# A top-32 attention with two feed-forward blocks on one core: the mask becomes one parametric relu on ScalarE, loads move to SyncE, and the splitting of the weight pieces is shared between VectorE and GpSimd

## The edit

The penalty tile and GpSimd's subtraction go: ScalarE applies one Prelu in place (slope 1 above the threshold, 2^63 below), takes the exponentials right behind it, and GpSimd only sets threshold minus maximum, one element in a partition. The high half of the probabilities, the inverse of their sum, the transposing DMAs and the product with v follow one slot sooner, and the feed-forward units begin at slot 4 instead of 5. All the early loads are issued by SyncE: w_in in four parts in slots 3 to 6, w2 in two in slots 9 and 10, the rest in its start. The product of w3 with the output matrix is spread over slots 2 to 20. Of each weight piece's low half VectorE makes the first quarter, and GpSimd the other three quarters, with two instructions (a scaling in place, a subtraction).

Left out below are semaphores, waits that follow from the counts (w_in_loaded 16 * KD, pieces_lowered), and the buffer that the first sums of v are written to.

```diff
-PENALTY = float(2 ** 60)
+STEEP = float(2 ** 63)
...
-FIRST_UNIT_SLOT = 5
+FIRST_UNIT_SLOT = 4
...
-WPROD_FIRST = 7
+PRODUCTS_IN_SLOT = {2: 2, 3: 2, 4: 2, 5: 2, 6: 2, 7: 2, 8: 1, 9: 2, 11: 2, 12: 2, 13: 1, 14: 2, 15: 1, 16: 2, 17: 2,
+                    18: 1, 19: 2, 20: 2}
+PRODUCT_SLOTS = [slot for slot, n in PRODUCTS_IN_SLOT.items() for _ in range(n)]
+assert len(PRODUCT_SLOTS) == 4 * WBLK
+PRODUCT_COPIES = {PRODUCT_SLOTS[4 * i + 3] + 1: i for i in range(WBLK)}
+W_IN_LOADS = {3: 0, 4: 1, 5: 2, 6: 3}
+W2_LOADS = {9: 0, 10: 1}
...
-FIRST_V_SUM_SLOT, FIRST_V_BOUND_SLOT = 0, 3
-FIRST_V_SPLIT_SLOTS = (5, 7)
-MAGNITUDE_SLOTS = {7: 0, 8: 1, 9: 2, 10: 3, 12: 4, 13: 5, 14: 6, 15: 7}
+FIRST_V_SUM_SLOT, FIRST_V_BOUND_SLOT = 3, 5
+FIRST_V_SPLIT_SLOTS = (6, 9)
+MAGNITUDE_SLOTS = {7: 0, 8: 1, 10: 2, 11: 3, 12: 4, 13: 5, 14: 6, 15: 7}
 SUM_PEAKS = [12, 13, 4, 5, 6, 7, 14, 15]
-W_IN_SCALE_SLOT, AB_SCALE_SLOT = 17, 18
-W3O_SCALE_SLOT = 26
-W_OUT_LOAD_SLOTS = {23: 0, 24: 1, 25: 2, 26: 3}
-W_OUT_SUM_SLOTS = {29: 0, 31: 1, 33: 2, 35: 3}
-W_OUT_SCALE_SLOT = 37
-SPLIT_SLOTS = {first + i: number + i for first, number, n in ((19, 0, 8), (27, 8, 4), (32, 12, 8), (41, 20, 8))
+W_IN_SCALE_SLOT, AB_SCALE_SLOT = 16, 18
+W3O_SCALE_SLOT = 25
+W_OUT_LOAD_SLOTS = {22: 0, 23: 1, 24: 2, 25: 3}
+W_OUT_SUM_SLOTS = {28: 0, 30: 1, 32: 2, 34: 3}
+W_OUT_SCALE_SLOT = 36
+SPLIT_SLOTS = {first + i: number + i for first, number, n in ((18, 0, 8), (26, 8, 4), (31, 12, 8), (40, 20, 8))
                for i in range(n)}
-FIRST_LOAD_SLOT = 45
+FIRST_LOAD_SLOT = 44
...
-    for late in (5, 6):
+    for late in (4, 5):
         t = Tile(slot - late)
-        if t.exists() and t.ends_pair() and late == (6 if t.pair() % PAIRS == 0 else 5):
+        if t.exists() and t.ends_pair() and late == (5 if t.pair() % PAIRS == 0 and t.chunk > 0 else 4):
...
+    def early(a, i):
+        if i < STORED:
+            return a[:, :, 0, :]
+        return a[:, 0:PIECE // KD]
+    def late(a, i):
+        if i < STORED:
+            return a[:, :, 1:KD, :]
+        return a[:, PIECE // KD:PIECE]
+    def pieces_lowered(n):
+        return 2 * n
...
+            def load_w_in(k):
+                sp.dma_start(w_in_whole[:, k, :], w_in_d[k * P:(k + 1) * P, :]).then_inc(w_in_loaded, 16)
+            def load_w3(half):
+                cols = slice(half * FF2 // 2, (half + 1) * FF2 // 2)
+                sp.dma_start(w3t[:, :, cols], w3t_d.rearrange("(j p) i -> p j i", p=P)[:, :, cols]).then_inc(w3_loaded[half], 16)
+            def see_second(n, first, last):
+                if n == 1:
+                    sp.wait_ge(magnitudes_set, 2)
+                sp.dma_start(weight2[:, first:last, :],
+                             (w1_d, w2_d)[n][first * P:last * P, :].rearrange("(k p) n -> p k n", p=P)).then_inc(w1_seen, 16)
...
+                sp.dma_start(wo2[:, :, :], wo2_d.rearrange("(j p) n -> p j n", p=P)).then_inc(w3_loaded[0], 16)
+                load_w3(0)
                 sp.wait_ge(zeros_set, 2)
                 load_v(0)
+                load_w3(1)
                 load_q(0, 1)
                 load_k(0, 1)
+                see_second(0, 0, KD)
...
-                send_probs(Tile(slot - 4))
-                done = slot - WPROD_FIRST - 2
-                if 0 <= done < 2 * WBLK and done % 2 == 0:
-                    store_w3o(done // 2)
+                for u in units_in(slot - 1):
+                    if u.second and not (u.c == NCHUNK - 1 and u.number + 6 >= SECOND):
+                        load_ahead(u)
+                if slot in W_IN_LOADS:
+                    load_w_in(W_IN_LOADS[slot])
+                if slot in W2_LOADS:
+                    half = W2_LOADS[slot]
+                    see_second(1, 2 * half, 2 * half + 2)
                 if slot in SPLIT_SLOTS:
                     load_piece(SPLIT_SLOTS[slot])
+                send_probs(Tile(slot - 3))
+                if slot - 1 in PRODUCT_COPIES:
+                    store_w3o(PRODUCT_COPIES[slot - 1])
...
-                for u in units_in(slot):
-                    if u.second and not (u.c == NCHUNK - 1 and u.number + 6 >= SECOND):
-                        load_ahead(u)
...
+                for u in units[:1]:
+                    unit(u)
...
-                for u in units[:1]:
-                    unit(u)
-                if 0 <= product < 2 * WBLK:
-                    weight_product(2 * product)
                 for u in units[1:]:
                     unit(u)
-                if 0 <= product < 2 * WBLK:
-                    weight_product(2 * product + 1)
+                for u, product_slot in enumerate(PRODUCT_SLOTS):
+                    if product_slot == slot:
+                        weight_product(u)
...
-            def load_w_in():
-                act.dma_start(w_in_whole[:, :, :], w_in_d.rearrange("(k p) n -> p k n", p=P)).then_inc(w_in_loaded, 16)
-            def see_second(n):
-                if n == 1:
-                    act.wait_ge(magnitudes_set, 2)
-                act.dma_start(weight2[:, :, :], (w1_d, w2_d)[n].rearrange("(k p) n -> p k n", p=P)).then_inc(w1_seen, 16)
-            def load_w3(half):
-                cols = slice(half * FF2 // 2, (half + 1) * FF2 // 2)
-                act.dma_start(w3t[:, :, cols], w3t_d.rearrange("(j p) i -> p j i", p=P)[:, :, cols]).then_inc(w3_loaded[half], 16)
-            def start_loads():
-                act.wait_ge(q_loaded[0], 32)
-                act.wait_ge(k_loaded[0], 16)
-                act.dma_start(wo2[:, :, :], wo2_d.rearrange("(j p) n -> p j n", p=P)).then_inc(w3_loaded[0], 16)
-                load_w3(0)
-                load_w3(1)
-                see_second(0)
-                load_w_in()
...
-            def set_edges(t):
+            def set_threshold(t):
...
-                act.activation(thr[:, r:r + 1], top[:, r, TOP_K - 1:TOP_K], ACT.Copy, scale=PENALTY
+                act.activation(lowered[:, r:r + 1], top[:, r, TOP_K - 1:TOP_K], ACT.Copy, scale=-SCALE
                                ).then_inc(threshold_set, 1)
-                act.activation(negm[:, r:r + 1], top[:, r, 0:1], ACT.Copy, scale=-SCALE).then_inc(maximum_set, 1)
-            def penalise(t):
+            def mask(t):
...
-                wait(act, masked_done, t.n)
                 r = t.ring(4)
-                act.activation(pen[:, :], sc[:, t.ring(RING), :], ACT.Relu,
-                               bias=thr[:, r:r + 1], scale=-PENALTY).then_inc(pen_done, 1)
+                row = sc[:, t.ring(RING), :]
+                act.activation(row, row, ACT.Prelu, bias=lowered[:, r:r + 1], scale=SCALE, alpha=STEEP
+                               ).then_inc(masked_done, 1)
...
-                act.activation(row, row, ACT.Exp, bias=negm[:, r:r + 1],
-                               scale=SCALE, accum_out=total[:, r:r + 1]).then_inc(exp_done, 1)
+                act.activation(row, row, ACT.Exp, bias=above[:, r:r + 1],
+                               accum_out=total[:, r:r + 1]).then_inc(exp_done, 1)
...
-                    act.wait_ge(w_in_loaded, 16)
+                    act.wait_ge(w_in_loaded, 16 * KD)
                     src = w_in_whole[:, :, 512 * (i - 2):512 * (i - 1)]
                 else:
-                    act.wait_ge(w1_seen, 16 if i < 2 else 32)
+                    act.wait_ge(w1_seen, 16 if i < 2 else 48)
...
-                if slot == 9:
-                    see_second(1)
-                set_edges(Tile(slot - 2))
-                penalise(Tile(slot - 2))
+                set_threshold(Tile(slot - 2))
                 for u in before[-1:]:
                     evacuate(u)
-                for u in before[:-2]:
+                mask(Tile(slot - 2))
+                exponentials(Tile(slot - 2))
+                copy_scores(Tile(slot + 2))
+                for u in before[:-1]:
                     high_gate(u)
-                copy_scores(Tile(slot + 2))
-                for b, j in V_SUMS.get(slot, ()):
-                    sum_v(b, j, Tile(slot - 3))
-                high_probs(Tile(slot - 3))
                 ready = weighed_in(slot)
-                for u in before[-2:-1]:
-                    high_gate(u)
-                exponentials(Tile(slot - 2))
                 if ready is not None:
                     high_xt(ready)
+                for b, j in V_SUMS.get(slot, ()):
+                    sum_v(b, j, Tile(slot - 2))
+                high_probs(Tile(slot - 2))
...
+                if slot in SPLIT_SLOTS:
+                    high_piece(SPLIT_SLOTS[slot])
                 if slot in MAGNITUDE_SLOTS:
                     set_magnitudes(MAGNITUDE_SLOTS[slot])
-                if slot in SPLIT_SLOTS:
-                    high_piece(SPLIT_SLOTS[slot])
-                done = slot - WPROD_FIRST
-                if 0 <= done < 2 * WBLK and done % 2 == 1:
-                    i = done // 2
+                if slot in PRODUCT_COPIES:
+                    i = PRODUCT_COPIES[slot]
...
```

(55 more changed lines are left out.)

## The program it belongs to

```python
# q, k, v: (4, 8, 576, 64), so 2304 tokens of width 512; float32
scores = scale * np.matmul(q, k.transpose(0, 1, 3, 2))
kth = np.partition(scores, -32, axis=-1)[..., -32:-31]
scores = np.where(scores >= kth, scores, -1000000000.0)
scores = scores - np.max(scores, axis=-1, keepdims=True)
attn = np.exp(scores)
attn = attn / (np.sum(attn, axis=-1, keepdims=True) + 1e-09)
x = np.matmul(attn, v)                       # then heads side by side: (2304, 512)
h = x @ w_in                                 # (512, 2048)
x = (h * (1.0 / (1.0 + np.exp(-1.702 * h)))) @ w_out          # (2048, 512)
a, b = x @ w1, x @ w2                        # (512, 1024) each
out = (a * b @ w3) @ w_out2                  # (1024, 1024), (1024, 512)
```

## Baseline

| | before |
|---|---|
| median of 3 runs | 1083.38 us (1082.99 to 1087.78) |
| the profiled execution | 1087.76 us, its span 1086.0 us |
| PE (TensorE matmul) busy | 951.4 us, 88% |
| DVE (VectorE) busy | 894.4 us, 82% |
| ACT (ScalarE) busy | 712.5 us, 66% |
| POOL (GpSimd) busy | 690.3 us, 64% |
| penalty subtraction on POOL, 144 times | 203.0 us, 1409 ns each |
| chain that ended last | PE 46%, DVE 28%, issue 10%, POOL 6%, DMA 4%, ACT 4% |

### Its profile

One profiled execution on the slowest core, in us unless ns is written; L12 is line 12 of the kernel. 1 busy time (PEld: TensorE's weight loads), 2 busy tenths in 40 slices (PEclk: granted clock), 3 DMA queues, 4 the chain that ended last, 5 costly groups with the idle time before them and its releaser, 6 DMA issues.

```text
span 1086.0 us, 22149 instructions
## 1 busy us (share of the span) xinstructions
PE 951.4 (88%) x7672; PEld 650.2 (60%) x7676; DVE 894.4 (82%) x1984; ACT 712.5 (66%) x1606; POOL 690.3 (64%) x770
## 2 busy tenths in 40 slices
PE   0358897877679899999989999999899999999988
PEld 0123344555445577667756776777577767777767
DVE  0987989999999999989999899999999999431010
ACT  0587767578676767866787578767875787443122
POOL 0365565556579876977788669867896699623001
PEclk9989998889888999999999999999999999999999
DMA  9836459977448756585637575856475637534154
GB/s 296 313 63 163 96 144 249 324 213 178 101 110 200 199 110 150 118 217 122 148 74 175 113 150 113 239 117 146 73 189 105 151 72 177 99 97 125 32 157 140
DMA packets 252112, 164.52 MB, mean 151 GB/s; under 512 B 195936, under 2 KB 208224, under 8 KB 251488
## 3 DMA queue, kind: packets, MB, share of 16 engines
q1 hardware_dynamic: 247296, 148.42, 56.8%
q10 hardware_dynamic: 4704, 14.68, 3.6%
HBM read 102.76 MB, written 13.11 MB: 107 GB/s over the span
## 4 chain that ended last, share of the span: by engine, by line
PE 46%; DVE 28%; issue 10%; POOL 6%; DMA 4%; ACT 4%; ACTq 2%; SPq 1%; DVEq 0%; POOLq 0%
PE ff_ps L692 37%; DVE search L1092 4%; DVE search L1080 4%; DVE search L1086 3%; PE x_T_ps L646 3%; DVE top L1083 3%; PE scores_ps L627 3%; DVE top L1075 3%; DVE gate L1116 2%; PE ff_ps L684 2%; POOL scores L1322 2%; DMA v_rows<-v_rows_in 1%; DVE top L1095 1%; POOL g_low L1365 1%; POOL scores L1341 1%
## 5 line engine op out<-in xcount | busy, mean ns | idle before, releaser
L1322 POOL TENSOR_TENSOR scores<-scores,penalty 128x576 f32<-128x576 f32 x144 | 203.0, 1409 | 157.7 <-ACT penalty L845 156.5
L692 PE MATMUL ff_ps<-x_high,w_ring 128*128 128x288 f16 x1024 | 196.8, 288 | 7.5 <-DVE x_low L1245 3.8
L1343 POOL TENSOR_TENSOR prob_rows<-scores,prob_rows 128x576 f16<-128x576 f32 x144 | 187.0, 1299 | 12.0
L1341 POOL TENSOR_SCALAR scores<-scores,inverse_total 128x576 f32<-128x576 f32 x144 | 110.8, 769 | 89.3 <-ACT prob_rows L873 88.2
L627 PE MATMUL scores_ps<-keys,queries 64*64 64x288 f32 (+1 forms) x1280 | 109.2, 449 | 64.6 <-ACT scores L824 55.4
L692 PE MATMUL ff_ps<-x_T_high,w_in_high 128*128 128x288 f16 x448 | 130.4, 291 | 22.9 <-DVE gate L1116 18.2
L692 PE MATMUL ff_ps<-x_low,w_ring 128*128 128x288 f16 x512 | 147.1, 287 | 0.0
L855 ACT ACTIVATE scores<-scores,edges 128x576 f32<-128x576 f32 x144 | 110.6, 768 | 37.0 <-POOL scores L1322 36.6
L1075 DVE MAX8 top<-scores 128x8 f32<-128x576 f32 x144 | 107.8, 748 | 28.7 <-ACT scores L824 28.7
L692 PE MATMUL ff_ps<-x_T_high,w_in_low 128*128 128x288 f16 x448 | 130.0, 290 | 0.0
L692 PE MATMUL ff_ps<-x_T_low,w_in_high 128*128 128x288 f16 x448 | 130.0, 290 | 0.0
(11 more groups left out here) (116 smaller groups left out, 2090.0 us busy)
## 6 DMA issues: line engine op xcount, KB each, us to landing
w_ring<-second_weights SPq DMA_DIRECT2D x192, 256.0 KB, 2.9
queries<-q_T SPq DMA_DIRECT2D x32, 288.0 KB, 4.5
keys<-k_T SPq DMA_DIRECT2D x8, 576.0 KB, 6.5
out<-y_out SPq DMA_DIRECT2D x32, 144.0 KB, 2.9
v_rows<-v_rows_in SPq DMA_DIRECT2D x4, 1024.0 KB, 6.6
w_T<-w_T_in ACTq DMA_DIRECT2D x2, 2048.0 KB, 21.7
second_weight<-w ACTq DMA_DIRECT2D x2, 2048.0 KB, 15.2
w_in_whole<-w_in ACTq DMA_DIRECT2D x1, 4096.0 KB, 23.7
```

The costliest lines, as they stand in the source:

```text
L692: last = nc.tensor.matmul(out, stationary[i], moving[j], start=first and n == 0, stop=last_one and n == 2)
L1322: pool.tensor_tensor(row, row, pen[:, :], ALU.subtract).then_inc(masked_done, 1)
L1341: pool.tensor_scalar(row, row, rinv[:, r:r + 1], 1.0, ALU.mult, ALU.mult).then_inc(norm_done, 1)
L1343: pool.tensor_tensor(rows[:, rows_place(t), 1, 0:S], row, rows[:, rows_place(t), 0, 0:S], ALU.subtract).then_inc(prob_low, 1)
```

## On the chip

The kernel needs nearly the same time, 0.47% less.

The changed kernel took 1080.82 us (median of 12 runs, 1076.03 to 1083.1), beside 1084.78 us for the kernel before on the same chip (12 runs). The ratio is 0.9953, with an interval of 0.9932 to 0.9974: half a per cent faster, where 1043 us had been forecast. The profiled execution took 1083.1 us, its span 1081.3 us.

What follows compares the result with a forecast made beforehand. VectorE was taken to bound up to about 330 us, TensorE later. Start 17, pieces 15, one slot less 6 and mask chain 2 sum to 40 us less, so 1043 us, range 1024 to 1064.

Steps and rivals of the forecast that it cites:

- VectorE bounds up to about 330 us and TensorE later: Whole kernel: VectorE 59.41 of 60 us busy up to about 330 us, later TensorE 98.61 of 100 us.
- the end moves by what the front gains: Later stretch, TensorE full: whatever time the front gains was to bring the end of the kernel forward.
- takes nothing off either engine: Later stretch: the change was to take no work off TensorE or VectorE there.
- The start gains 17 us: Start: with SyncE issuing loads, ScalarE's first copy of scores comes near 10 us, not 27.96; 17 us gained.
- The pieces give 15 us: Weight pieces' low halves: about 48 us of VectorE work, three quarters (36 us) leave it; 15 us counted.
- the shorter mask chain 2: Mask chain of each tile: shorter, counted as only 2 us, as TensorE bounds later.
- One slot less before the units gives 6 us: Ahead of the feed-forward units: one slot less, about 6 us gained.
- VectorE's inverse waits for GpSimd in the same slot: Piece stretches: VectorE's inverse waits for GpSimd in the same slot; a reason to count 15 of 36 us.
- The strongest way to the other side: ScalarE, each tile: Prelu needs another table, two 1.28 us reloads, about 370 us, near 1300 us; slower given 0.05.

## Review

### Why the prediction was wrong

40 us less were forecast, and 4.0 were measured. The main cause of the small gain: the change gains 19 us at the start and loses 22.5 us again in its steady part, between tiles 54 and 132 of 144, because the inverse, the high half and what follows them now come a slot sooner. The inverse of a tile's sum stands in the same slot as its mask and exponentials, and ScalarE's queue is ordered so that these wait behind an evacuation, and the evacuations of the next units (copies of their sums out of PSUM) behind the inverse. From 370 to 950 us of the trace VectorE waits 42.6 us for the sum (15.0 before), ScalarE 53.5 us for the inverse (12.9 before), TensorE 25.8 us for the gates (13.3 before), and TensorE, which bounds that part, is busy 548.3 of 580 us instead of 561.7. Between tiles 54 and 132 its idle time grew from 15.0 to 28.0 us, which is 13.0 of the 22.5; the other 9.5 us are busy time of TensorE, whose cause isn't shown. With all of this put back a whole slot later, the orders of ScalarE, VectorE and TensorE with it, and Prelu, the moved loads and the shared pieces kept, the stretch takes 470.0 us, against 491.0 in the changed kernel and 468.5 before. With the two orders on ScalarE mended (mask and exponentials ahead of the evacuation, the high half behind the evacuations) and the sooner rows kept, it takes 476.9 us and the kernel 1065.05 us.

Step by step, as the prediction put it:

1. *VectorE bounds up to about 330 us and TensorE later, and "the end moves by what the front gains".* The busy shares were read rightly (in the kernel before VectorE was busy 59.41 of 60 us, later TensorE 98.61 of 100), but the conclusion was wrong. It holds where the later part is unchanged: with the loads alone moved to SyncE, a lead of 18.3 us at tile 0 came out as 17.1 us at the end of the span, and as 13.5 us in the medians, 1071.49 against 1085.01 us. But the change touched the order of every slot. That it "takes nothing off either engine" was read as no effect; what it did was to add waits between them. This is the step that failed: the steady part took 491.0 us instead of 468.5, 22.5 us that the forecast had at nothing.

2. *The start gains 17 us, as SyncE issues the loads.* Right: the first copy of scores came at 8.96 us instead of 27.96, and the first MAX8 19.0 us earlier. But the search isn't the bound everywhere behind it: with the loads alone moved, the lead over the kernel before fell from 19.4 us at tile 6 to 12.8 at tile 12 (it was 17.5 at tile 132), in a stretch from 50 to 108 us where VectorE was busy for 48.2 of 58 us.

3. *The pieces give 15 us, the shorter mask chain 2.* Mis-sized, and no run has either alone. The changed kernel and the three variants of it that keep the sooner rows take 358.1 to 361.2 us for tiles 0 to 54, the kernel with the moved loads alone 366.0: so 5 to 8 us for the pieces, Prelu, the early product and the sooner rows together. (With the whole slot put back it is 367.0, but there TensorE waited 26.3 us for transposing DMAs that stood behind piece loads in SyncE's queue.) VectorE's work on pieces fell from 48.8 to 29.6 us, 19.2 us and not the 36 counted. Scaled from the old pieces a quarter would be 12 us, and 28 passes at the 0.46 us that one takes undisturbed are 13; but 22 of the 28 began while GpSimd made the other three quarters, and ended 0.27 to 0.29 us after it. And a part of what VectorE saved became waiting: in 270 to 330 us it was busy for 55.07 us instead of 59.41. GpSimd, at 52.77 of 60 us there, fills as forecast.

4. *One slot less before the units gives 6 us.* Right in size: from tile 132 to the end the changed kernel takes 219.4 us, before 224.1, with the whole slot put back 225.7. So that slot brings 5 to 6 us once, and with its orders costs 21.0 us in the steady part (491.0 against 470.0).

5. *VectorE's inverse waits for GpSimd in the same slot.* This was named, but only as a brake on the pieces. But the wait came 27 times, up to 3.6 us long, in the 580 us from 370 us on, where no piece is split. In one slot of the trace (at 848 us) the inverse starts 2.05 us after Prelu does, and Prelu stood behind an evacuation that waited 1.49 us for TensorE; in those 580 us ScalarE's waits for TensorE ahead of one were up to 4.3 us long.

6. *The strongest way to the other side, a table for Prelu: about 370 us.* It didn't occur: one table load in the run, and 771 ns for Prelu against 775 for the exponential. The Trainium skill, "ScalarE activation tables: per-element evaluation and per-set limits", section "What a function is on this engine", says that with the same operands an instruction costs the same whichever table is read, and that two functions in one set need no switch. The trace agrees, with 771 and 775 ns for nearly the same operands (the exponential also sums) and no second table load.

What stays open: the 9.5 us that TensorE is busy longer in the steady part (6.1 us of it, of 8.4 in all, still stand in the kernel with the two orders mended), and how the 5 to 8 us of the front divide between the pieces, Prelu, the early product and the sooner rows.

### What to carry to other kernels

In a software pipeline of engines that work in order, moving a stage a slot sooner takes its slack away from every slot, and the gain comes only once, at the end (here 22.5 us against 5). Before it is moved, write down the chain that it tightens (here mask, exponentials, sum, inverse, high half, evacuation, gate, TensorE) and look for the instruction in each queue that waits for the bottleneck engine and stands ahead of a link; two such places cost 14 us here (7.0 and 7.1). The same holds for DMA queues: a load that waits for a buffer held up the transposing DMA behind it by 3.4 us. And take the start of the same instruction of every tile in both traces: it tells in one table that a lead was won and then lost, which busy shares don't.

### What the runs showed of the hardware

A VectorE pass with two inputs in SBUF took over three times as long when GpSimd ran beside it. The pieces of the kernel after, 128x256 elements on VectorE, minimum, median and maximum in ns (all executions of the line):

```profile
L1262 DVE SCALAR_TENSOR_TENSOR w_in_low<-piece,scale,w_in_high x8: 466/756/1568, 224.9 to 271.8; 128x256 f16<-128x256 f32 x8
L1262 DVE SCALAR_TENSOR_TENSOR w_out_low<-piece,scale,w_out_high x8: 459/1452/1575, 287.2 to 342.1; 128x256 f16<-128x256 f32 x8
```

A slow one, with the pass before it, and what GpSimd did at that time, from the timelines:

```profile
341.42 0.74 DVE L1106 MAX8 top<-search 128x8 f32<-128x576 f32 x1
342.08 1.57 DVE L1262 SCALAR_TENSOR_TENSOR w_out_low<-piece,scale,w_out_high 128x256 f16<-128x256 f32 x1
```

```profile
341.73 1.64 POOL L1386 TENSOR_TENSOR w_out_low<-piece,w_out_high 128x768 f16<-128x768 f32 x1
```

The same pass that takes 0.46 us elsewhere took 1.57 us, and it ends at 343.65, 0.28 us behind GpSimd's end at 343.37. That is no single case. Of the 28 passes of this line, the 22 that began while GpSimd's subtraction for a piece (L1386) ran took 0.69 to 1.57 us, and each ended 0.27 to 0.29 us after the subtraction, whenever it had begun; the six that began outside it took 0.46 or 0.47 us. MAX8 (one input in SBUF) keeps its 0.74 us beside GpSimd, as the first row shows. The Trainium skill, "SBUF — State Buffer", section "Who interferes with whom", says that a VectorE instruction with two inputs in SBUF contends with a GpSimd instruction that reads SBUF, and its section "Summary: rules for kernel authors" that the second of the two to issue is blocked until the first finishes; these rows agree. So the sharing made its own obstacle: the three quarters that GpSimd took ran beside the quarter that VectorE kept, and VectorE spent 29.6 us on it instead of 13.
